# A new start and a new end for a windowed attention and two-layer network kernel

### What does this kernel compute?

```python
w = weight_gen - max(weight_gen, -1); w = exp(w); w = w / (sum(w) + 1e-9)   # (4, 4096, 8 heads, 7 taps)
x_pad = concat([zeros(6 rows), x])                                          # (4, 4096, 192)
x1[b, s, h, :] = sum over k of w[b, s, h, k] * x_pad[b, s + k, h, :]        # 24 channels a head
h = x1.reshape(16384, 192) @ w_in                                           # 192 x 2048
g = where(h >= 1, h, where(h <= -1, 0, (h + 1)**2 / 4))
out = g @ w_out                                                             # 2048 x 192
```

### What does the change do?

At the start: the turned side rows of the first group are picked out by two TensorE products with a selection matrix into a PSUM bank, and ScalarE and VectorE make their high and low parts from there; no DMA is used. The units of the first four hidden tiles run in another order, pair 0 first. For the second group's tap sums VectorE makes three of the seven products and GpSimd four and three sums, so that VectorE's last reduction covers four tiles of taps instead of eight. The loads of the weights' third part and the weight roundings are reordered, one rounding is moved to VectorE, and for tiles 1 to 4 the square and the gate of a tile go ahead of the high and low part of the tile before. At the end: the last tile pair of hidden products runs with the main products of tile 10 alone; the side products of tile 10 and all of 11 follow on 128 rows; the last tile's side products go to a bank of their own, added last.

```diff
-HIGHS_AFTER = {2: ("in", 4), 3: ("in", 5), 5: ("out", 2), 6: ("in", 6), 7: ("in", 7), 9: ("out", 3)}
-SECOND_SUMS_AFTER = {2: ((0, 0),), 3: ((0, 1),), 4: ((0, 2),), 5: ((0, 3),), 6: ((1, 0),), 7: ((1, 1),),
-                     8: ((1, 2), (1, 3))}
+HIGH_ORDER = (0, 2, 1, 3, 5, 6, 7)
+HIGHS_AFTER = {4: ("out", 1), 5: ("in", 5), 6: ("out", 2), 7: ("in", 6), 8: ("in", 7), 9: ("out", 3)}
+OPEN_TILES = (1, 2, 3, 4)
+SECOND_SUMS_AFTER = {7: (0,), 8: (1, 2), 9: (3,)}
+KEPT, EARLY_TAPS = 4, 2
-FIRST_UNITS, FIRST_LAST_UNITS = (0, 1, 3, 4, 2, 6, 7), (5, 8)
+FIRST_UNITS = ((0, 0), (0, 1), (1, 0), (1, 1), (0, 6), (0, 7), (0, 3), (0, 4), (0, 2), (1, 6), (0, 5), (0, 8),
+               (1, 7), (1, 3), (1, 4), (1, 2), (1, 5), (1, 8))
...
 sync:
-            copy_side(sp, 0, 0, side_high_copied, xt_side_high, 0)
-            copy_side(sp, 0, 0, side_low_copied, xt_side_low, 1)
 gpsimd, second group:
+            tap(3)
+            out_low(pool, nc.gpsimd, 0)
+            tap(4)
+            tap(5)
+            add_to(0)          # tap product 0 += tap product 4
+            tap(6)
+            in_low_part(pool, nc.gpsimd, 4)
             out_low(pool, nc.gpsimd, 1)
-            in_low_part(pool, nc.gpsimd, 4)
             in_low_part(pool, nc.gpsimd, 5)
-            taps(EARLY_TAPS, K)
+            add_to(1)
+            add_to(2)
 scalar:
-            in_high_part(0)
+            for half in HIGH_ORDER[:EARLY_IN]:
+                in_high_part(half)
             first_main_high(0)
-            rest_high(0, 0)
             first_swap_high(0)
             first_main_high(1)
+            exponent(0, 1)
+            act.wait_ge(first_side_moved, 2)
+            nc.scalar.activation(xt_side_high[0][:], acc_rest[0][:], ACT.Copy)
             first_swap_high(1)
-            ...
+            out_high(0)
...
+                        if b == 0 and is_first(pair) and n in OPEN_TILES:   # and the last tile of all
+                            squared(pair, b, n)
+                            gate_top(pair, b, n - 1)
 vector:
+            nc.vector.transpose(by_step(first_rest_turn), by_step(acc_rest[1][:, 0:STEP * REST]))
             first_turn_main(1)
+            first_low(0)
             softmax(0, 1, "sum")
+            nc.vector.tensor_tensor(xt_side_low[0][:], acc_rest[0][:], xt_side_high[0][:].bitcast(F32), ALU.subtract)
             softmax(0, 1, "inverse")
+            first_low(1)
-            tap_weights(dve, nc.vector, 0, 1)                # now on GpSimd
...              # the four parts of xt_swap_low, lower rows first
+            for k in range(EARLY_TAPS):
+                second_tap(k)
 tensor:
+            def move_side(parity):
+                nc.tensor.matmul(first_side[:, :, parity, :], side_rows[parity][:], by_lane(first_rest_turn),
+                                 start=True, stop=True).then_inc(first_side_moved, 1)
-            warm(WARM_PRODUCTS[1])
-            for j in FIRST_UNITS:
-                for n in range(FIRST_TILES):
+            for parity in range(2):
+                move_side(parity)
+            for k, j in FIRST_UNITS:
+                for n in (2 * k, 2 * k + 1):
                     hidden_unit(0, 0, n, j)
...
+                if b == 1 and is_last(pair) and k == NP - 1:
+                    last_tiles()       # hidden tiles 14 and 15, main products of tile 10
+                    return
-            for n in range(NT - 2 * LAG, NT - 2):
+            last_rest(NT - 2 * LAG - 2)
+            for n in range(NT - 2 * LAG - 1, NT - 2):
                 last_rest(n)
                 last_main(n)
             last_rest(NT - 2)
-            last_rest(NT - 1)
+            final_rest(NT - 1)         # three products into slot[0]
 vector, end:
             nc.vector.tensor_tensor(last_sum, acc_rest[1][LOWER, :], last_upper, ALU.add)
+            dve.wait_ge(rest_side_done, LAST_RESTS + 1)
+            nc.vector.tensor_tensor(last_sum, slot[0][LOWER, :], last_sum, ALU.add)
             nc.vector.transpose(out_rest[LOWER, :], last_sum)
```

More of the change, by code:

```diff
@@ L45 @@
 MAIN = 32
-FIRST_SOFTMAX_AFTER = ({7: ("max",), 12: ("sum", "inverse")}, {5: ("max",), 11: ("sum", "inverse")})
+FIRST_SOFTMAX_AFTER = ({9: ("max",), 12: ("sum", "inverse")}, {5: ("max",), 11: ("sum", "inverse")})
 FIRST_EXP_AFTER = (11, 10)
@@ L118, in build @@
         ident = sb("ident", [P, P])
+        side_rows = [sb(f"side_rows{i}", [P, P]) for i in range(2)]
         xt_high = [sb(f"xt_high{b}", [P, GT], F32R) for b in range(2)]
@@ L382, in _ @@
             for q in range(QUADS):
+                load_rest(sp, 0, 1, q)
+            for q in range(QUADS):
                 load_x(sp, 0, 1, q)
@@ L403, in copy_turned @@
                 copy_side(sp, pair, b, side_low_copied, xt_side_low, 1)
-            for q in range(QUADS // 2):
-                load_part(sp, 1, 0, q)
-            copy_side(sp, 0, 0, side_high_copied, xt_side_high, 0)
-            copy_side(sp, 0, 0, side_low_copied, xt_side_low, 1)
[L409 to L412, removed]
+            for part in range(2):
+                for q in range(QUADS):
+                    load_part(sp, 1, part, q)
             for side in range(2):
@@ L495, in pairs_of, with tap, add_to @@
             return t.rearrange("p (k t c i) -> p k t c i", k=2, c=CH, i=2)
-        late_pairs, early_pairs = [pairs_of(taps_all[:, i * EARLY_TAPS:(i + 1) * EARLY_TAPS].rearrange("p a t c -> p (a t c)"))
+        kept_pairs, added_pairs = [pairs_of(taps_all[:, i * KEPT:(i + 1) * KEPT].rearrange("p a t c -> p (a t c)"))
                                    for i in range(2)]
         def second_place(k):
-            half = early_pairs if k < EARLY_TAPS else late_pairs
-            return half[:, k % EARLY_TAPS // 2, :, :, k % 2]
+            half = kept_pairs if k < KEPT else added_pairs
+            return half[:, k % KEPT // 2, :, :, k % 2]
         def convolve_second(pool):
-            def taps(first, last):
-                for k in range(first, last):
-                    tap_product(nc.gpsimd, 1, k, second_place(k)).then_inc(second_tap_made, 1)
+            def tap(k):
+                tap_product(nc.gpsimd, 1, k, second_place(k)).then_inc(second_tap_made, 1)
+            def add_to(k):
+                nc.gpsimd.tensor_tensor(second_place(k), second_place(k), second_place(KEPT + k), ALU.add
+                                        ).then_inc(second_tap_made, 1)
             pool.wait_ge(x_loaded[1], 16 * QUADS)
             pool.wait_ge(taps_ready, 2)
-            taps(0, EARLY_TAPS)
+            tap(3)
+            out_low(pool, nc.gpsimd, 0).then_inc(out_low_done, 1)
+            tap(4)
+            tap(5)
+            pool.wait_ge(second_kept_made, 1)
+            pool.wait_ge(second_tap_made, 2)
+            add_to(0)
+            tap(6)
+            in_low_part(pool, nc.gpsimd, 4).then_inc(in_low_done, 1)
             out_low(pool, nc.gpsimd, 1).then_inc(out_low_done, 1)
-            in_low_part(pool, nc.gpsimd, 4).then_inc(in_low_done, 1)
             in_low_part(pool, nc.gpsimd, 5).then_inc(in_low_done, 1)
-            taps(EARLY_TAPS, K)
+            pool.wait_ge(second_kept_made, 3)
+            pool.wait_ge(second_tap_made, 5)
+            add_to(1)
+            add_to(2)
             in_low_part(pool, nc.gpsimd, 6).then_inc(in_low_done, 1)
@@ L532, in is_second @@
             return b == 1 and is_first(pair)
[L534 to L539, removed]
         def spread(t):
@@ L556, in tap_weights @@
                 wait_conv(eng, pair, b, 2)
-            ops.tensor_tensor(taps.rearrange("p t h k -> p (t h) k"), exp_of(pair, b)[:, :, 0:K],
+            ops.tensor_tensor(taps.rearrange("p t h k -> p (t h) k"), gen_exp[:, :, 0:K],
                               spread(gen_inv[:]), ALU.mult).then_inc(taps_ready, 1)
@@ L611, in _ @@
             nc.gpsimd.memset(gen_exp[:, :, K:K + 1], EPS).then_inc(eps_set, 1)
+            pool.wait_ge(ident_done, 2)
+            for parity in range(2):
+                rows = ident[:].rearrange("p (q two c) -> p q two c", q=QUADS, two=2)[:, :, parity, :]
+                for side in range(2):
+                    nc.gpsimd.tensor_copy(side_rows[parity][:, side * SIDE:(side + 1) * SIDE
+                                                            ].rearrange("p (q c) -> p q c", q=QUADS), rows
+                                          ).then_inc(side_rows_done, 1)
             def lows(pair, b):
-                wait(pool, rest_high_done, pair, 2, b + 1)
+                wait(pool, rest_high_done, pair, 2, b)
                 rest_low(nc.gpsimd, b).then_inc(rest_low_done, 1)
@@ L638, in _ @@
             in_low_part(pool, nc.gpsimd, 0).then_inc(in_low_done, 1)
+            in_low_part(pool, nc.gpsimd, 1).then_inc(in_low_done, 1)
+            shift(pool, nc.gpsimd, 0, 1)
+            for half in range(2, EARLY_IN):
+                in_low_part(pool, nc.gpsimd, half).then_inc(in_low_done, 1)
             pool.wait_ge(first_conv_done, 1)
```

(110 more changed lines are left out.)

55 lines of the change are left out of this document (29 added, 26 removed).

### What did one profiled run look like?

The page is one execution under the profiler, slowest core; times in us unless marked ns, Lnnn a source line. Parts: engine busy times, 40 slices in busy tenths (PEclk is TensorE's granted clock), DMA queues, the critical chain, the costliest instruction groups (busy, mean ns, idle before and its releaser), DMA issues.

```text
span 1132.8 us, 28137 instructions
## 1 busy us (share of the span) xinstructions
PE 1120.0 (99%) x9780; PEld 1098.0 (97%) x9780; DVE 790.5 (70%) x1280; ACT 879.5 (78%) x1655; POOL 810.9 (72%) x579
## 2 busy tenths in 40 slices
PE   8999999999999999999999999999999999999997
PEld 6899999999999999999999999999999999999997
DVE  6877677776677776677766677766777767777665
ACT  4877788787787877877777877777787778878775
POOL 6778887677876768867678776778767688676700
PEclk9999999999999999999999999999999999999999
DMA  7423334323344223344223343233442233432111
GB/s 152 96 55 55 71 74 79 64 54 53 65 78 79 58 44 66 68 79 78 51 42 69 74 79 59 52 60 65 79 79 56 39 69 72 79 72 51 27 47 29
DMA packets 287257, 74.15 MB, mean 65 GB/s; under 512 B 266304, under 2 KB 268352, under 8 KB 287232
## 3 DMA queue, kind: packets, MB, share of 16 engines
q1 hardware_dynamic: 280784, 72.92, 33.1%
q10 hardware_dynamic: 6448, 0.90, 0.6%
HBM read 24.10 MB, written 12.58 MB: 32 GB/s over the span
## 4 chain that ended last, share of the span: by engine, by line
PE 95%; DVE 2%; POOL 1%; ACT 1%; DMA 0%; issue 0%; ACTq 0%; DVEq 0%
PE slot L999 45%; PE acc_main L1026 30%; PE acc_rest L1037 20%; POOL taps_all L462 1%; DVE gate_low L815 0%; DMA x_in<-in_x 0%; DVE slot L809 0%; DVE conv L844 0%; POOL in_low L586 0%; DVE taps_all L462 0%; ACT gate_high L684 0%; DVE taps_all L844 0%; ACT xt_swap_high L706 0%; POOL out_w_main L594 0%; DVEq L93 0%
## 5 line engine op out<-in xcount | busy, mean ns | idle before, releaser
L1026 PE MATMUL acc_main<-gate_high,out_w_main 64*128 64x512 f32 x2024 | 620.6, 386 | 1.0 <-DVE gate_low L815 1.0
L815 DVE TENSOR_TENSOR gate_low<-slot,gate_high 128x512 fp32r<-128x512 f32 x510 | 352.8, 692 | 326.8 <-ACT gate_high L684 321.9
L673 ACT ACTIVATE half_relu<-slot 128x512 f32<-128x512 f32 x510 | 304.0, 596 | 184.8 <-PE slot L999 180.7
L1026 PE MATMUL acc_main<-gate_low,out_w_main 64*128 64x512 f32 x1012 | 390.7, 386 | 0.0
L1037 PE MATMUL acc_rest<-gate_high,out_w_side 64*128 64x512 f32 x1012 | 390.7, 386 | 0.0
L1037 PE MATMUL acc_rest<-gate_low,out_w_side 64*128 64x512 f32 x1012 | 390.7, 386 | 0.0
L1026 PEld LDWEIGHTS acc_main<-gate_high,out_w_main 64*128 64x128 f32 x2024 | 363.6, 184 | 9.2 <-DVE gate_low L815 1.9
L809 DVE SCALAR_TENSOR_TENSOR slot<-slot,square 128x512 f32<-128x512 f32 x510 | 350.4, 687 | 2.7 <-ACT square L679 2.7
L684 ACT ACTIVATE gate_high<-slot 128x512 fp32r<-128x512 f32 x510 | 304.4, 597 | 48.6 <-DVE slot L809 43.9
L679 ACT ACTIVATE square<-half_relu 128x512 f32<-128x512 f32 x512 | 321.1, 627 | 0.0
L462 POOL TENSOR_TENSOR taps_all<-x_in,tap_w 128x768 f32<-128x768 f32 x188 | 291.2, 1558 | 0.0
(11 more groups left out here) (150 smaller groups left out, 1796.9 us busy)
## 6 DMA issues: line engine op xcount, KB each, us to landing
x_in<-in_x SPq DMA_DIRECT2D x122, 132.0 KB, 3.1
out<-taps_all SPq DMA_DIRECT2D x189, 64.0 KB, 1.8
xt_side_high<-rest_turn SPq DMA_DIRECT2D x64, 128.0 KB, 3.0
xt_side_low<-rest_turn SPq DMA_DIRECT2D x64, 128.0 KB, 3.2
xt_swap_high<-xt_high SPq DMA_DIRECT2D x62, 128.0 KB, 2.4
xt_swap_low<-xt_low SPq DMA_DIRECT2D x62, 128.0 KB, 2.8
taps_all<-taps_all SPq DMA_DIRECT2D x31, 128.0 KB, 2.2
gen_in<-in_weight_gen SPq DMA_DIRECT2D x122, 28.0 KB, 2.0
```

The lines of the kernel that those rows point to most:

```text
L673: nc.scalar.activation(half_relu[n % 2][:], tile_slot(pair, b, n)[:], ACT.Relu, scale=0.5, bias=0.5).then_inc(relu_done, 1)
L815: nc.vector.tensor_tensor(gate_low[n % GATES][:], tile_slot(pair, b, n)[:], gate_high[n % GATES][:].bitcast(F32), ALU.subtract).then_inc(g ...
L1026: ins = nc.tensor.matmul(acc_main[b][:], out_w_main[rows, n, 1 if j == 1 else 0, :], gate[rows, :], start=(turn == 0 and i == FIRST_MAIN), ...
```

### How fast was the old version?

| what | value |
|---|---|
| median of 3 runs | 1134.53 us (1134.28 to 1134.54) |
| the profiled execution's own time | 1134.42 us |
| its span | 1132.8 us |
| PE busy | 1120.0 us, 99% of the span |
| DVE, ACT, POOL busy | 790.5, 879.5, 810.9 us |
| one 64-row product of 512 columns (PE) | 386 ns |
| square, relu, high part (ACT), one tile | 627, 596, 597 ns |
| gate, low part (DVE), one tile | 687, 692 ns |
| one tap product, one tap sum (POOL) | 1558, 1865 ns |
| PE busy, 0 to 16.3 us / 16.3 to 29.4 us | 12.27 of 16.30 / 11.66 of 13.10 us |
| PE busy, 29.4 to 1118 us / 1118 to 1132.8 us | 1087.17 of 1088.60 / 8.92 of 14.80 us |

### What was predicted before the run?

TensorE was taken to bound the kernel, busy 1087.17 of 1088.60 us from 29.4 to 1118 us, so only start and end could move: 1134.5 - 2.9 - 1.1 = 1130.5 us, range 1128.6 to 1132.4 us.

### Did it help?

The kernel needs nearly the same time, 0.17% more.

The changed kernel takes 1135.9 us (median of 20 runs, 1135.55 to 1137.23) against 1134.3 us before (20 runs, 1134.08 to 1134.66): ratio 1.0017, 95% interval 1.0011 to 1.0023. It is 1.6 us slower; the forecast was 1130.5 us. Seven of the 20 runs after took 1136.8 to 1137.2 us at a granted clock of 0.998 and the other 13 took 1135.6 to 1136.1 us at 0.999, so the median speaks for the larger group.

A forecast was written before the change was run, and what follows sets the result against it.

The forecast's parts named there:

- The start saves 2.9 us: Before the long TensorE stretch: earlier first relu, shorter tile interval and fewer later waits on low parts, together 2.9 us.
- The first relu was forecast for 20.8 us: First group's start: side rows from PSUM bring the first relu from 22.26 to 20.8 us, 1.4 us earlier.
- Tile 6 was forecast for 27.5 us: First group: squares ahead of high parts cut tile intervals from 2.0 to 1.6 us; tile 6 starts at 27.5, not 29.93.
- The 0.5 us forecast for the later waits: After tile 6 starts: some 0.5 us of TensorE's later waits on low parts goes too.
- GpSimd's longer queue should still deliver the fifth weight part: GpSimd at the start: the fifth weight part comes near 30 us, before TensorE asks for it near 32 us.
- VectorE's two extra products ahead of the first gate: VectorE at the start: two tap products before the first gate, named only as part of the slower case.
- The end saves 1.1 us: Kernel's end: the last transpose starts near 1127.3 instead of 1128.44 us, 1.1 us earlier.
- The wait in front of the last side products: TensorE at the end: 0.90 us idle before 1125.68 us, to be filled by seven moved steps returning as full-height products.
- the ScalarE copy of 0.60 us: End chain: this 0.60 us copy leaves the chain and one sum of 0.68 us comes in.
- The way to the slower side that the prediction named: VectorE and GpSimd both late, stalling tiles 4 to 10 over 4 us; 1136.5 us at some 6 us; slower 0.03.

### Why was the prediction wrong?

Forecast: 1130.5 us, faster, because a new start would save 2.9 us and a new end 1.1 us. Measured: 1135.9 us against 1134.3 before, 1.6 us slower.

**The main cause.** The change re-queued the work around the second and third groups on ScalarE, VectorE and GpSimd, and that cost 4.0 us. It gave VectorE three of the second group's seven tap products and GpSimd three additions. It moved one weight rounding to VectorE, the second output rounding to after tile 4, the third output rounding and three input roundings one or two tiles later, and the third group's maximum from after tile 7 to after tile 9 (a move that the printed part of the diff leaves out). With exactly these put back as before, and the new start (with its order of weight loads) and the new end kept, the kernel took 1131.87 us, 2.4 us faster than before the change and 4.0 us faster than the changed kernel. The new end alone gave 1133.48 us on the kernel before, 0.87 us less; so the new start gives 1.6 us beside it (1133.48 - 1131.87). In sum: 1134.35 - 0.87 - 1.6 + 4.0 = 1135.9 us. The 4.0 and the 1.6 us are differences of these same runs, so the sum is a division of the measured times and no second proof.

**"The start saves 2.9 us": right in kind, too large, and outweighed.** The first relu was forecast for 20.8 us and came at 20.21 us (22.26 before). That step held: the side rows from PSUM and the new order of units do bring the first tile forward. Tile 6 was forecast for 27.5 us and came at 30.19 us, later than the 29.93 us before. Even with the queues put back it came at 29.07 us, 0.86 us early instead of 2.4. The gain was there up to the gate of tile 2, at 24.49 us instead of 27.49, and then went: tile 6 waits for tile 2's low part, which the new order puts behind the gate of tile 3, and ahead of that gate VectorE waits 1.08 us for GpSimd's first four tap products and reduces them for 0.95 us. The 0.5 us forecast for the later waits did come: from tile 6 to the second group 23.06 us instead of 23.59.

**"GpSimd's longer queue should still deliver the fifth weight part": the step that failed.** The sentence itself came true, but it was all that the prediction asked of the queue. It checked the queue only against the weight parts that it must deliver, put the tap sums behind them at nothing, and so had no term for the re-queueing. For the weights it was right: the fifth part's low half was there at 31.6 us, tile 8 asked from 34.8 us. What the queue delivers last is the second group's tap sums. Four products and three additions take 12.9 us (1.55 + 3.04 + 1.73 + 2.19 + 4.38) where seven products took 10.6 us (6.05 + 4.57), and the last addition ends at 39.3 us where the last product had ended at 36.6. VectorE's reductions, ScalarE's roundings and the DMAs of the second group all come after it. When the queue ended at 35.4 us, with the division of the taps and all roundings put back, the kernel took 1133.32 us. When only the users of the sums were put one tile later in their queues, TensorE's wait of 1.78 us in the first group shrank to 0.53 us and 1.49 us appeared in front of the second group's last operand; the time stayed at 1135.89 us. As that edit also issued the operand's transfer 0.5 us later, and the transfer took up to 4.4 us instead of 3.1, how much of the loss hangs on the place of the wait stays open.

**VectorE's two extra products ahead of the first gate: given no time in the sum.** The products took 1.27 and 2.05 us, and the gates of tiles 0 and 1 ran from 22.81 us; with the products gone the first of them ran at 21.70 us. GpSimd lost time too: its low part of the first output weights took 3.5 us instead of 2.0. With the products' weights read from PSUM and the third product put beside the other two, a product took 0.95 us and the kernel 1134.68 us, 1.6 us less than the same kernel without these two edits (the changed one with the rounding back on ScalarE, 1136.27 us). By the Trainium skill, page "SBUF — State Buffer", section "Who interferes with whom", a VectorE instruction with two SBUF inputs contends with a GpSimd instruction that reads SBUF, and the port pair that they share is an exclusive lock. The trace of the changed kernel agrees down to the order: the two engines' instructions end in turn, GpSimd's tap product at about 20.1 us, VectorE's first product at 20.9, GpSimd's first subtraction at 22.1, VectorE's second product at 22.9 and GpSimd's second subtraction at 23.5 us.

**The moved rounding was left out of the sum.** On ScalarE it takes 0.62 us; on VectorE it took 2.41 us, ending 0.3 us after a GpSimd addition, and TensorE waited 1.57 us at tile 6. The same section of that page of the Trainium skill says that a VectorE copy or cast can contend likewise, in a 2-port mode. The traces name no mode, but they agree with the lock: beside GpSimd's tap products, in the kernel with only the tap work put back, the rounding again ended 0.3 us after the GpSimd instruction under way. But moved back alone it changed nothing: 1136.27 us, with tile 6 at 29.30 us and the gain lost again by waits of 1.46 and 1.79 us behind the late tap sums.

**Undoing one half also fails.** With the division of the tap work put back alone the kernel took 1136.29 us, and 1136.09 us with the rounding too: GpSimd then stood 3.13 us for the second output rounding, which the change had put after tile 4, and the taps ended near 38.3 us. With the roundings' order back as well it took 1133.32 us. The last 1.45 us came from the third group's maximum: GpSimd stood 3.45 us for it, with the second group's low parts queued behind. How the 4.0 us divide between the single moves stays open, since each undo only counts once the others are made.

**"The end saves 1.1 us": nearly right in size, with one step missed.** The new end alone gave 0.87 us. The last transpose started 0.9 us earlier relative to the second group's start, against 1.1 forecast. The wait in front of the last side products (0.90 us before) is gone, as forecast. But the ScalarE copy of 0.60 us did not leave the chain: VectorE's first sum waited 1.09 us for it, and from the end of the side products that the copy reads to the last transpose it is 2.7 us instead of 2.0, the one sum that came in.

The way to the slower side that the prediction named, VectorE and GpSimd both late with stalls in tiles 4 to 10, is close to what happened; the largest stall came later, near tile 12. It took less than the 4 us of stalls that the prediction asked for: TensorE's waits on low parts in the first group add up to 3.9 us against 1.4 before, 2.5 us more, since the start and the end together gave 2.5 us and not 4.0. The measured 0.17% lies in the class "within 0.2%", which had 0.11; slower by more had 0.03.

### What carries over to other kernels?

When work is moved between engines to relieve the start, follow each moved instruction to the last one behind it in every in-order queue, not only to the next consumer: here the price was paid 10 to 25 us later, at the next group. Price a moved elementwise operation beside what the neighbour engine does at that moment, and count whether the new division is less work in sum (10.6 us of products became 12.9 us on GpSimd alone). If an undo of one part changes nothing, look in its trace for the new wait before acquitting that part.

### What did the hardware show that I had not expected?

- A GpSimd sum of 768 columns takes 2.19 us when both inputs and the output are interleaved in pairs, and 1.85 us in the usual layout. A tap product that writes the interleaved layout costs the same as one that does not (about 1.54 us each).
- The same rounding of 128x512 on VectorE took 2.41 us beside a GpSimd addition of 2.19 us and 1.41 us beside its tap products of about 1.5 us (run with only the tap work put back), against 0.62 us on ScalarE.
- A VectorE product of 768 columns took 0.95 us with one input in PSUM, and 1.27 and 2.05 us with both in SBUF, beside the same GpSimd work.
- After a wait of 1.81 us TensorE went on at full clock for 0.6 us and then at half of it for 3.4 us, in the profiled execution of the kernel with the products' weights in PSUM; that cost about 1.55 us there. The changed kernel and the one with only the rounding moved back stood 1.78 and 1.79 us at the same place and kept a granted clock of 1.00 in their profiled executions. So a late operand can cost more than its wait.
